# Sharing the tail blocks of two query tiles in masked attention, with both normalisations ahead of an exponential

**Profiler page.** The page is one execution under the profiler, slowest core; times in us unless marked ns, Lnnn a source line. Parts: engine busy times, 40 slices in busy tenths (PEclk is TensorE's granted clock), DMA queues, the critical chain, the costliest instruction groups (busy, mean ns, idle before and its releaser), DMA issues.

```text
span 1155.8 us, 20527 instructions
## 1 busy us (share of the span) xinstructions
PE 1111.6 (96%) x6850; PEld 1007.2 (87%) x6851; DVE 519.1 (45%) x1188; ACT 418.5 (36%) x821; POOL 346.8 (30%) x349
## 2 busy tenths in 40 slices
PE   6999999999999859999999999999999999999996
PEld 5999999999999838888888888898989989898995
DVE  6877777777777553223223224450312214031210
ACT  5767777777777612111111112420211102021110
POOL 1222222200000047788689993200101010010000
PEclk9999999999999959999999999999999999999998
DMA  8222322223223238855445635100101010010000
GB/s 228 64 52 51 78 66 61 51 51 77 66 61 121 77 112 291 270 181 191 157 142 195 224 103 177 38 10 19 37 10 46 3 49 4 18 36 9 19 1 27
DMA packets 101761, 100.35 MB, mean 87 GB/s; under 512 B 62752, under 2 KB 71968, under 8 KB 101216
## 3 DMA queue, kind: packets, MB, share of 16 engines
q1 hardware_dynamic: 88736, 71.01, 20.2%
q0 software_dynamic: 4880, 16.00, 4.4%
q10 hardware_dynamic: 8112, 12.89, 3.5%
HBM read 73.43 MB, written 22.03 MB: 83 GB/s over the span
## 4 chain that ended last, share of the span: by engine, by line
PE 65%; issue 24%; POOL 5%; DVE 2%; POOLq 1%; ACT 0%; DVEq 0%
PE scores L918 6%; PE scores L917 6%; PE scores L916 6%; PE scores L830 4%; PE ptr L830 4%; PE scores L832 4%; PE ptr L832 4%; PE scores L831 4%; PE ptr L831 4%; PE bankx L830 3%; PE pvo L830 3%; PE bankx L832 3%; PE pvo L832 3%; PE pvo L831 3%; PE bankx L831 3%
## 5 line engine op out<-in xcount | busy, mean ns | idle before, releaser
L680 PE MATMUL pvo<-v_raw,pT 128*128 128x64 f32 (+1 forms) x1440 | 182.0, 274 | 5.1 <-ACT x_pair L975 2.1
L680 PEld LDWEIGHTS pvo<-v_raw,pT 128*128 128x128 f32 x1440 | 171.9, 192 | 15.6 <-issue 13.4
L1162 DVE SCALAR_TENSOR_TENSOR p_sb<-scores,thr,e_sb 128x576 f32<-128x576 f32 x144 | 117.8, 818 | 78.0 <-ACT e_sb L953 74.3
L1125 ACT ACTIVATE hTc<-scores 128x384 fp32r<-128x384 f32 x96 | 46.8, 491 | 253.8 <-PE scores L918 248.8
L917 PE MATMUL scores<-xnT,w_hl 128*128 128x384 f32 x384 | 129.3, 337 | 0.0
L916 PE MATMUL scores<-xnT,w_hl 128*128 128x384 f32 x384 | 129.3, 337 | 0.0
L918 PE MATMUL scores<-xnT,w_hl 128*128 128x384 f32 x384 | 129.3, 337 | 0.0
L558 POOL TENSOR_TENSOR w_hl<-w_raw,w_hl 128x4096 fp32r<-128x4096 f32 x14 | 126.7, 9050 | 1.1
L628 POOL DMA_INDIRECT out<-xm x18 | 17.7, 984 | 356.8 <-DVE xm L1457 356.8
L953 ACT ACTIVATE e_sb<-scores,negm 128x576 f32<-128x576 f32 x144 | 106.6, 740 | 48.4 <-DVE negm L1153 46.1
L491 POOL TENSOR_TENSOR thr<-neg_tau,negm 128x1 f32<-128x1 f32 x144 | 27.3, 190 | 320.1 <-DVE negm L1153 320.1
(11 more groups left out here) (217 smaller groups left out, 2101.6 us busy)
## 6 DMA issues: line engine op xcount, KB each, us to landing
w_raw<-in_moe_w SPq DMA_DIRECT2D x16, 2048.0 KB, 9.2
w_raw<-in_moe_w_ch SPq DMA_DIRECT2D x4, 2048.0 KB, 9.1
y_sorted<-y_sb ACTq DMA_DIRECT2D x25, 256.5 KB, 3.5
x_sorted<-ring SPq DMA_DIRECT2D x23, 256.0 KB, 5.7
xg<-x_sorted ACTq DMA_DIRECT2D x23, 256.0 KB, 6.0
q1T<-q1T SPq DMA_DIRECT2D x30, 144.0 KB, 2.4
q_raw<-in_q SPq DMA_DIRECT2D x32, 128.0 KB, 2.4
v_raw<-in_v SPq DMA_DIRECT2D x32, 128.0 KB, 2.4
```

What stands on the lines that cost most here:

```text
L680: mm = pe.matmul(pvo[:, 0:width], pT[:, (par + i) % 2, c, :], v_raw[:, par, c, heads, :].rearrange("p h d -> p (h d)"), start=(c == 0), st ...
L1162: dve.scalar_tensor_tensor(p_sb[:, i % 3, 0:S].rearrange("p (a c) -> p a c", **two), scores[:, (par + i) % 2, :, 0:HALF], thr[:, m:m + 1], ...
```

**Old kernel.**

- time, median of 3: 1159.26 us (1158.46 to 1161.84)
- profiled execution: 1157.56 us, span 1155.8 us
- TensorE busy: 1111.6 us, 96% of the span
- VectorE busy: 519.1 us, 45%
- ScalarE busy: 418.5 us, 36%
- GpSimd busy: 346.8 us, 30%
- VectorE, ScalarE busy between 150 and 200 us: 39.61 and 36.78 us of 50

**Reference program.**

```python
def _attn_ref(q, k, v, tau):
    scale = 1.0 / np.sqrt(q.shape[-1])
    scores = scale * np.matmul(q, k.transpose(0, 1, 3, 2))
    thresh = np.max(scores, axis=-1, keepdims=True) - tau
    scores = np.where(scores >= thresh, scores, -1000000000.0)
    scores = scores - np.max(scores, axis=-1, keepdims=True)
    attn = np.exp(scores)
    attn = attn / (np.sum(attn, axis=-1, keepdims=True) + 1e-09)
    return np.matmul(attn, v).astype(np.float32)
# then: x = attention output as (B, S, H*D); x = _moe_ref(x, ...); return _moe2_ref(x, ...)
```

**Patch.** Two neighbouring tiles of one head form a unit (0 and 1, 2 and 3, 5 and 6, 7 and 8); the mixed tile 4 is a unit alone. Of a unit, the first tile's tail of 64 columns stays where it is, and GpSimd copies the second tile's tail into the 64 columns behind it, where the zero padding stood. TensorE transposes four blocks for the first tile of a unit and five for the second, the fifth holding both tails. The product of the shared block is taken once, 128 columns wide, with a v tail that has zeros where the two tiles must not mix; both tiles of a unit lie side by side in one PSUM bank until then. So the two products of a unit end together, and ScalarE normalises both in the step in which the unit's last product is made, ahead of the next tile's exponential. The two halves of the split of the next pair's inputs, of which one stood ahead of an exponential, now both follow it.

```diff
+        PLACE = {0: 0, 1: 1, 3: 0, 4: 1}
+        SHARED = [(0, 1), (2, 3), (MIX,), (MIX + 1, MIX + 2), (MIX + 3, MIX + 4)]
+        def role(i):
+            u = [i in unit for unit in SHARED].index(True)
+            return u, SHARED[u], len(SHARED[u]) == 2, i == SHARED[u][-1]
+        def p_of(i):
+            u, unit, two, _ = role(i)
+            at = (i - unit[0]) * NJ * P
+            return p_two[:, PLACE[u], at:at + S] if two else p_mix[:, 0:S]
...
+            def tail_beside(hp, i, par):
+                u, unit = role(i)[0:2]
+                n = hp * NT + i
+                pool.wait_ge(s_prob, n + 1)
+                ge(pool, s_tp, n - 3)
+                pool.tensor_tensor(p_two[:, PLACE[u], S:NJ * P], p_of(i)[:, BODY:S], all_of(one, [P, TAIL]), ALU.mult
+                                   ).then_inc(s_beside, 1)
...
             def step(hp, par, splits):
                 for i in range(NT):
                     threshold(hp, i, par)
+                    before = back(hp, i, par, 1)
+                    if (i > 0 or not isinstance(hp, int) or hp > 0) and role((i - 1) % NT)[2:] == (True, True):
+                        tail_beside(*before)
...
-                for c in range(NJ):
-                    mm = pe.transpose(weights_out[:, c * P:(c + 1) * P], p_sb[:, i % 3, c * P:(c + 1) * P], ident[:, :])
+                u, unit, two, ends = role(i)
+                p = p_of(i)
+                for c in range(NJ - 1):
+                    mm = pe.transpose(weights_out[:, c * P:(c + 1) * P], p[:, c * P:(c + 1) * P], ident[:, :])
+                if ends:
+                    tails = (p_two[:, PLACE[u], :] if two else p_mix)[:, BODY:NJ * P]
+                    if two:
+                        pe.wait_ge(s_beside, hp * len(PLACE) + list(PLACE).index(u) + 1)
+                    mm = pe.transpose(weights_out[:, BODY:NJ * P], tails, ident[:, :])
                 mm.then_inc(s_tp, 1)
...
-                ge(pe, s_norm, n)
+                u, unit, two, ends = role(i)
+                ge(pe, s_norm, n - (i - unit[0]))
...
-                for c in range(NJ):
-                    mm = pe.matmul(pvo[:, 0:width], pT[:, (par + i) % 2, c, :],
+                for c in range(NJ - 1):
+                    mm = pe.matmul(out, pT[:, (par + i) % 2, c, :],
                                    v_raw[:, par, c, heads, :].rearrange("p h d -> p (h d)"),
-                                   start=(c == 0), stop=(c == NJ - 1))
+                                   start=(c == 0 and i == unit[0]), stop=False)
+                if ends:
+                    tails = v_tail[:, par, heads.start, :] if two else v_tail[:, par, :, 0:DH]
+                    mm = pe.matmul(pvo[:, 0:2 * DH], pT[:, (par + i) % 2, NJ - 1, :], tails, start=False, stop=True)
                 mm.then_inc(s_pv, 1)
...
             def take_transposes(hp, i, par):
+                chunks = NJ if role(i)[3] else NJ - 1
                 act.wait_ge(s_tp, hp * NT + i + 1)
-                act.copy(pT[:, (par + i) % 2, :, :],
-                         weights_out[:, 0:NJ * P].rearrange("p (c q) -> p c q", q=P)).then_inc(s_pt, 1)
+                act.copy(pT[:, (par + i) % 2, 0:chunks, :],
+                         weights_out[:, 0:chunks * P].rearrange("p (c q) -> p c q", q=P)).then_inc(s_pt, 1)
...
+                if two:
+                    for x, i in enumerate(unit):
+                        j, head = (i, 0) if i <= MIX else (i - MIX - 1, 1)
+                        m = par * NT + i
+                        act.activation(x_pair[:, par, j, head * DH:(head + 1) * DH], pvo[:, x * DH:(x + 1) * DH],
+                                       ACT.Copy, scale=rinv[:, m:m + 1]).then_inc(s_norm, 1)
...
-            LONG_STEPS = (SLOT["k"] + 1, SLOT["q"] + 1, SLOT["tails"])
-
             def step(hp, par, has_tiles, has_prev, has_prep):
                 for i in range(NT):
-                    taken = has_prep and i - 1 in LONG_STEPS
-                    if not taken and (has_prev if i < 3 else has_tiles):
-                        normalise(*back(hp, i, par, 3))
                     if has_prev if i < 1 else has_tiles:
                         take_transposes(*back(hp, i, par, 1))
-                    for use in PREP:
-                        if has_prep and i == SLOT[use] + 1:
-                            high(hp + 1, use, 1 - par, bankx, 1)
-                    if has_prep and i in LONG_STEPS and (has_prev if i < 2 else has_tiles):
+                    if (has_prev if i < 2 else has_tiles) and role((i - 2) % NT)[3]:
                         normalise(*back(hp, i, par, 2))
                     if has_tiles and i < NT - 1:
                         exp_tile(hp, i + 1, par)
                     elif has_prep and i == NT - 1:
                         exp_tile(hp + 1, 0, 1 - par)
+                    if has_prev and has_tiles and i == SLOT["tails"]:
+                        if has_prep:
+                            act.wait_ge(s_xfull, filled(hp + 1, "tails") + 1)
+                        take_tail(hp - 1)
                     for use in PREP:
                         if has_prep and i == SLOT[use]:
-                            high(hp + 1, use, 1 - par, bankx, 0)
-                    if has_prev and has_tiles and i == SLOT["tails"]:
-                        take_tail(hp - 1)
+                            for h in range(2):
+                                high(hp + 1, use, 1 - par, bankx, h)
```

More of the change, by code:

```diff
@@ L122, in build @@
         k_raw = sb(att, "k_raw", [P, 2, NJ, 2, DH])
-        v_raw = sb(att, "v_raw", [P, 2, NJ, 2, DH])
+        v_raw = sb(att, "v_raw", [P, 2, NJ - 1, 2, DH])
+        v_tail = sb(att, "v_tail", [P, 2, 2, 2 * DH])
         kT = sb(att, "kT", [P, 2, 2, S], F32R)
@@ L127, in build @@
         e_sb = sb(att, "e_sb", [P, 2, S])
-        p_sb = sb(att, "p_sb", [P, 3, NJ * P])
         pT = sb(att, "pT", [P, 2, NJ, P])
@@ L184, in build @@
         assert 5560 <= ZONE - 2 * D - 2 * PITCH - RING * D
+        prob_rows = ExitStack()
+        sb(prob_rows, "slots_and_outer_rows", [P, 4 * SET + 2 * D + 2 * PITCH])
+        p_two = sb(prob_rows, "p_two", [P, 2, NJ * P + S])
+        p_mix = sb(prob_rows, "p_mix", [P, NJ * P])
+        prob_rows.close()
+        assert 2 * S + 3 * NJ * P <= RING * D
         early = ExitStack()
@@ L246, in build @@
         s_prob = sem("s_prob")
+        s_beside = sem("s_beside")
         s_tp = sem("s_tp")
@@ L393, in load_v @@
                                  pair[h, 0:BODY, :].rearrange("(j p) d -> p j d", p=P)).then_inc(s_v[par], 16)
-                sp.dma_start(v_raw[0:TAIL, par, NJ - 1, :, :],
-                             pair[:, BODY:S, :].rearrange("h p d -> p h d")).then_inc(s_v[par], 16)
+                for rows, cols in ((slice(0, TAIL), slice(0, DH)), (slice(TAIL, P), slice(DH, 2 * DH))):
+                    sp.dma_start(v_tail[rows, par, :, cols],
+                                 pair[:, BODY:S, :].rearrange("h p d -> p h d")).then_inc(s_v[par], 16)
             def second_copy(hp, par):
@@ L549, in _ @@
             step(HP - 1, 1, False)
+            tail_beside(HP - 1, NT - 1, 1)
             def split_half(s, slot, half):
@@ L673, in pv_tile @@
                 pe.wait_ge(s_pt, n + 1)
-                ge(pe, s_norm, n)
+                u, unit, two, ends = role(i)
+                ge(pe, s_norm, n - (i - unit[0]))
                 if i == 0:
-                    pe.wait_ge(s_v[par], (hp // 2 + 1) * 48)
-                heads = slice(0, 2) if i == MIX else slice(int(i > MIX), int(i > MIX) + 1)
-                width = DH * (heads.stop - heads.start)
-                for c in range(NJ):
-                    mm = pe.matmul(pvo[:, 0:width], pT[:, (par + i) % 2, c, :],
+                    pe.wait_ge(s_v[par], (hp // 2 + 1) * 64)
+                heads = slice(int(i > MIX), int(i > MIX) + 1) if two else slice(0, 2)
+                out = pvo[:, (i - unit[0]) * DH:(i - unit[0] + 1) * DH] if two else pvo[:, 0:2 * DH]
+                for c in range(NJ - 1):
+                    mm = pe.matmul(out, pT[:, (par + i) % 2, c, :],
                                    v_raw[:, par, c, heads, :].rearrange("p h d -> p (h d)"),
-                                   start=(c == 0), stop=(c == NJ - 1))
+                                   start=(c == 0 and i == unit[0]), stop=False)
+                if ends:
+                    tails = v_tail[:, par, heads.start, :] if two else v_tail[:, par, :, 0:DH]
+                    mm = pe.matmul(pvo[:, 0:2 * DH], pT[:, (par + i) % 2, NJ - 1, :], tails, start=False, stop=True)
                 mm.then_inc(s_pv, 1)
@@ L956, in take_transposes, with normalise @@
             def take_transposes(hp, i, par):
+                chunks = NJ if role(i)[3] else NJ - 1
                 act.wait_ge(s_tp, hp * NT + i + 1)
-                act.copy(pT[:, (par + i) % 2, :, :],
-                         weights_out[:, 0:NJ * P].rearrange("p (c q) -> p c q", q=P)).then_inc(s_pt, 1)
-            def normalise(hp, i, par):
```

(26 more changed lines are left out.)

**After the run.** New time over old: 1.0194, so slower.

The changed kernel takes 1182.44 us (1177.71 to 1186.20) against 1159.18 us, a ratio of 1.0194 with an interval of 1.0147 to 1.0241: about 2% slower, where a gain of 10 us was forecast. Its profiled execution took 1185.28 us.

What follows compares the result with a forecast made beforehand. The prediction took TensorE to bound the attention: 20 us of its work saved would alone give 1139 us, and small waits give back about half, 10 us, making 1149 us, between 1138 and 1163.

Steps and rivals of the forecast that it cites:

- TensorE sets the pace, since it is busy 49.4 of 50 us: Attention stage: TensorE, busy 49.4 of 50 us, sets the pace, so shortening its work alone would give 1139 us.
- the 20 us of TensorE work saved: Attention: four transposes and four products fewer per pair of heads, 1.27 us a pair, 20 us over 16 pairs.
- Mask, maximum and exponential are 2.32 us a tile, near the 2.5 that TensorE would need: Second loop beside TensorE in attention: 0.82 + 0.75 + 0.75 = 2.32 us a tile, near TensorE's 2.5.
- The exponential starts 1 us later in each step with two normalisations: ScalarE in attention: waits for the same step's product, then does two normalisations of 0.32 us; exponential 1 us later.
- a margin of 1.3 us: Attention: time from a mask's end, 204.54, to the scores needing its buffer, 205.87; the shorter TensorE step shrinks it.
- TensorE gives back 10 us in small waits: Attention steps with two normalisations: small TensorE waits give back about half of the saving, 10 us.
- the slowdown that the prediction thought possible: Delayed exponential stops TensorE 0.5 us in each of 64 two-normalisation steps, 32 us against 20: 1171 us; slower 0.21.
- A tail product 128 columns wide costs no more than one of 64: TensorE's products in attention: assumed that the shared, wider tail product costs no more than 0.21 us.

**Why the prediction was wrong.**

**The main cause.** The forecast was a gain of 10 us, to 1149 us. The changed kernel is 23 us slower (1182.44 against 1159.18 us) because in the last of a pair's nine steps the exponential is held behind two normalisations that wait for a late product, and because TensorE's new wait ahead of the router's logits is followed, in ten of 14 pairs, by a fall of its granted clock from 1.0 to 0.5 in just that step. A step is counted here from the start of one tile's mask to the start of the next; the last step went from 2.77 to 4.45 us. 0.83 us of it is the order at full clock: the step took 3.60 us in the mean (3.52 to 3.62) where idle transposes (transposes whose result nobody uses) kept the clock up in every pair, and 3.60 to 3.61 us in the four pairs of the changed kernel without a low stretch. The other 0.85 us is the clock. Over 14 pairs this is 11.6 and 11.9 us; two shorter steps give back 3.5 us, and 5.1 us are lost behind the last mask (the profiled executions differ by 27.7 us). With the exponential put first again in that step alone the kernel took 1167.1 us; with seven idle transposes in TensorE's wait alone, 1166.3 us; with both, 1152.5 us; the kernel before took 1160.9 us beside these runs. So with the wait filled, the order alone was worth 13.7 us.

**TensorE sets the pace, since it is busy 49.4 of 50 us.** This step of the prediction failed, and all the gain hung on it: the 20 us of TensorE work saved were to come back as time. The kernel before with four transposes and four products a pair left out, which is that work, took 1156.4 us against 1160.9 us beside it, at most 4 us less, not 20. The pace was VectorE and ScalarE's chain: mask, maximum, exponential. Of a pair's nine steps, each counted by the tile whose mask begins it (0 to 8), five (2, 4, 5, 6 and 7) have their masks at the same distance, to 0.03 us, in the two kernels and in all four variants that were run, whatever TensorE had to do. With that work left out of the kernel before, its last step became 0.16 us shorter; there TensorE had held the chain. The Trainium skill says in "Perfetto Trace Analysis", section "Identifying the Most-Contended Engine", that the busy share of matmuls is not a good measure of how close a kernel is to its roofline. This case agrees that the share misleads: 49.4 of 50 us busy, and 20 us of work were worth at most 4. One of the two measures that the section gives in its place, the busy share of the weight loads, would have misled here too: it was 47.8 of 50 us before.

**Mask, maximum and exponential are 2.32 us a tile, near the 2.5 that TensorE would need.** The chain was seen and its plain step sized rightly: 2.31 us measured. But it was compared as if nothing else stood in it. In the kernel before the low parts of keys and queries (steps of 3.23 and 3.25 us), the tails' (2.63), the columns' copy (2.90) and the logits' addition (2.77) stand in the same chain, and a pair takes 24.08 us with them; with the changed kernel's order and wait both mended it still takes 23.67 us. What the forecast left out was to add up a pair's chain in order, and not one tile's.

**The exponential starts 1 us later in each step with two normalisations, against a margin of 1.3 us, and TensorE gives back 10 us in small waits.** The delay was sized about rightly: at full clock the last step's exponential starts 1.09 us after the maximum's end, where it was 0.23 us. What it costs was wrong. It was priced as waits of TensorE behind a margin, but in the last step it goes almost whole into the chain, which has no margin there: the next mask comes 0.83 us later. And the place was wrong. In the other three such steps of a pair nothing is lost: VectorE splits the next pair's inputs meanwhile (steps 1 and 3 even became 0.12 to 0.14 us shorter, and step 5 stayed at 2.62), and the mixed tile's two halves, in step 6, cost 0.03 us. Only the last step has no such work and follows the logits, where TensorE is late. That is why the slowdown that the prediction thought possible, 0.5 us in 64 steps and 1171 us, was still too small: measured were 1.68 us more in the mean of 14 last steps, half of it the clock's.

**A tail product 128 columns wide costs no more than one of 64.** This assumption of the prediction held in most places. In the changed kernel with both edits, where the clock stays full, a tail product took 0.19 to 0.23 us from its first instruction to the start of the next work in 57 of the 74 cases that can be read, and 0.27 to 0.38 us in the rest; one of 64 columns took 0.21 us. So the saving was not lost there.

**The clock.** The prediction did not think of it. A faster TensorE comes to a wait that it did not have (for VectorE's copy of the columns, 11.9 us in 14 passes), and after ten of these it runs at half speed in the very step whose products others wait for: this is about half of the loss. The Trainium skill describes in "TensorE: Matmul & The Clock Gate", section "HAM oscillation — how this bites in real kernels", a kernel whose TensorE waits several microseconds for a DMA between groups of matmuls and starts each next group at the low clock. The runs agree in kind, but not in length: here the waits were 0.75 to 0.9 us, and ten of 14 were followed by a low stretch, none with the wait filled. With the exponential put first and the wait left as it was, four low stretches remained in the profiled execution, so the wait alone does not decide it.

**Behind the last mask.** From the last mask to the end the changed kernel takes 766.7 us, against 761.4 to 761.8 us in the kernel before and the three variants with at most one low stretch up to there. In the variant with four low stretches it is 763.8 us. The rows put these 5 us down to the clock: in the changed kernel it is low for 41 us from the last mask on, in the kernel before for 28 us beginning 8 us later, and by the same product behind that stretch 5.0 us are lost.

**What stays open.** Why the same wait was followed by a low clock in some passes and not in others is not shown. No run shortened the chain itself.

**What to carry to other kernels.**

Before work is taken off an engine that looks full, follow one chain through a whole period, with everything that stands in it, and compare its length with the period; the same distances between the same instructions in step after step are its mark. When an engine's order puts an operation that waits for late work ahead of one that others wait for, price each place by itself: here one step of nine carried nearly the whole loss. An engine made faster can arrive early at its next wait, and on TensorE that wait cost clock as well as time in this kernel.

**What the hardware showed that was not expected.**

A wait of TensorE of 0.75 to 0.9 us once in 25 us was followed by a fall of its granted clock from 1.0 to 0.5 in ten of the attention's pairs, while in four others the same wait was followed by no change; the profiled execution of the kernel before, with no such wait, stayed at 1.0 up to the last mask. Many short waits went with fewer falls: with TensorE's saving alone in the kernel before, its products waited 12.9 us for normalisations in 31 pieces of at most 0.5 us, and the clock fell once. Idle transposes in that one wait made the changed kernel 16 us faster. A product of the shared tail, 128 columns wide, mostly took no longer than one of 64, as TensorE's timeline in the kernel with both edits shows: four products of 64 columns (two instructions each) start at 203.47 us, the tail product at 204.31 and the next scores at 204.50, which is 0.21 us for each of the four and 0.19 us for the wide one.

```profile
203.47 1.00 PE L724 MATMUL pvo<-v_raw,pT 128*128 128x64 f32 x8
204.31 0.44 PE L729 MATMUL pvo<-v_tail,pT 128*128 128x128 f32 x2
...
204.50 0.38 PE L693 MATMUL scores<-kT,q1T 128*128 128x288 f32 x1
```
